# Routing rounds in three pieces, 128-partition edges, borrowed weight buffers and an earlier token gather in a fused attention and mixture-of-experts kernel

### What is the reference?

```python
# q, k, v, a_re, a_im: (4, 8, 768, 48).  Per step t, with a_n = a * min(|a|, 0.999) / (|a| + 1e-6):
S_re, S_im = ar * S_re - ai * S_im + k_t v_t^T, ar * S_im + ai * S_re
y[:, :, t] = einsum('bhd,bhde->bhe', q[:, :, t], S_re)
x = y as (3072 tokens, 384)
# routing: 8 experts, at most 384 tokens each
logits = x @ w_gate
for idx in argsort(-logits.flatten()):          # best score first
    tok, e = idx // 8, idx % 8
    if tok is free and expert e has room: assigned[tok] = e
# per expert e, for its tokens: relu(x @ w1[e]) @ w2[e]        w1 384 x 1024, w2 1024 x 384
# then for all tokens: ((x @ w_a) * (x @ w_b)) @ w_out         w_a, w_b 384 x 1536, w_out 1536 x 384
```

### Which lines change?

Constants: `NRAW` 2 to 10, `EARLY_LOWS` 4 to 5, new `LATE_LOWS` 4, `ROUTE_LAYERS`, `ROUTE_LAST` and `PIECES_AFTER`. A search round is now three pieces, with a cut between `compare` and the upper edge, so route r has 23. The second maximum is written to all four partition groups by four reduces, and both edges are then one operation on 128 partitions each. The 12 pieces of the wide weights have homes in `w1s` (four), `xg`, `a_sb`, `ab`, `osb` and `raw` (two); the last two pieces take the first two homes once their low parts are made, and are loaded once more into `raw`. Low parts: five by POOL in route 0, one per ask; three by VectorE behind `route_start` of route 1; four by POOL after expert 0's w1 and w2. VectorE waits for `tokens_sent` before that `route_start`. One w2 tile instead of two is gathered ahead of the tokens. `turn_x` goes tile by tile, each with its own semaphore.

```diff
-NRAW = 2
+NRAW = 10
-EARLY_LOWS = 4
+EARLY_LOWS = 5
+LATE_LOWS = 4
-ROUTE_LAYERS = (1, 4, 7, 10, 13)
-ROUTE_LAST = ((1, 0), (2, 0), (3, 1), (6, 1))
-PIECES_AFTER = (2, 2, 1, 1, 1, 1, 0, 1)
+ROUTE_LAYERS = (1, 4, 8, 12)
+ROUTE_LAST = ((0, 0), (2, 0), (3, 0), (4, 1), (7, 1))
+PIECES_AFTER = (1, 2, 2, 1, 1, 1, 1, 1)
...
-            step(v.tensor_reduce(highest, marks[:], AX.X, ALU.max))
-            step(v.transpose(most_rows[:], highest.broadcast_to([QUAD, QUAD])))
-            step(v.tensor_reduce(everywhere, most_rows[:], AX.X, ALU.max))
+            step(v.tensor_reduce(highest[one], marks[:], AX.X, ALU.max))
+            step(v.transpose(most_rows[:], highest[one].broadcast_to([QUAD, QUAD])))
             for q in quads:
-                ins = v.tensor_scalar(lows[q, i + 1:i + 2], everywhere, steps[one, i:i + 1], lows[one, i:i + 1],
-                                      ALU.mult, ALU.add)
+                ins = v.tensor_reduce(everywhere[q], most_rows[:], AX.X, ALU.max)
             step(ins)
+            step(v.tensor_scalar(lows[:, i + 1:i + 2], everywhere, steps[:, i:i + 1], lows[:, i:i + 1],
+                                 ALU.mult, ALU.add))
             if i + 1 < NSEARCH:
                 step(thresholds(v, i + 1))
                 yield n[1]
                 compare(v, i + 1, ask, alone)
+                yield n[1]
...
-            for q in quads if i + 1 == NSEARCH else (one,):
-                ins = v.tensor_scalar(upper[q, i + 1:i + 2], above_it, over, upper[one, i:i + 1], ALU.add, ALU.min)
-            step(ins)
+            step(v.tensor_scalar(upper[:, i + 1:i + 2], above_it, over, upper[:, i:i + 1], ALU.add, ALU.min))
...
+        for i in range(TT):
+            pe.wait_ge(x_gathered[i], after_moves("x_gathered", p))
+            for bank, ks in zip(x_banks, range(KT)):
                 mm = nc.tensor.transpose(bank[:, i * P:(i + 1) * P], xg[:, i, ks * P:(ks + 1) * P], ident[:])
-            mm.then_inc(s["x_turned"], 1)
+                if i == TT - 1:
+                    mm.then_inc(s["x_turned"], 1)
...
+    homes = [in_w1s[:, n, :] for n in range(4)] + [flat3(x) for x in (xg, a_sb, ab, osb)] + [raw[:, n, :] for n in range(2)]
+    homes += homes[0:2]
+    again = homes[8:10]
...
+            for i in range(NPIECE):
+                if i >= NRAW:
+                    sp.wait_ge(w_low, i - NRAW + 1)
+                load(i, homes[i], w_loaded[i % NRAW])
+            for n in range(2):
+                sp.wait_ge(w_low, NRAW - 2 + n + 1)
+                load(NRAW + n, again[n], w_reloaded[n])
...
             for i in range(EARLY_LOWS):
-                pool.wait_ge(s["asked"], after("asked", 0, 2 * i + 1))
+                pool.wait_ge(s["asked"], after("asked", 0, i + 1))
...
+            pool.wait_ge(w_high, NPIECE)
             gather_w1(pool, 0)
-            gather_w2(pool, 0, range(2))
+            gather_w2(pool, 0, range(1))
             gather_tokens(pool, 0)
-            gather_w2(pool, 0, range(2, FT1))
+            pool.sem_inc(tokens_sent, 1)
+            gather_w2(pool, 0, range(1, FT1))
             split_weights(0, 2)
-            for i in range(EARLY_LOWS, NPIECE):
-                piece_low(i)
+            for i in range(NPIECE - LATE_LOWS, NPIECE):
+                pool.wait_ge(w_low, i)
+                if i >= NRAW:
+                    pool.wait_ge(w_reloaded[i - NRAW], 16)
+                piece_low(i, again[i % 2])
...
+            dve.wait_ge(tokens_sent, 1)
             for _ in route_start(dve, 1):
                 pass
+            dve.wait_ge(w_low, EARLY_LOWS)
+            for i in range(EARLY_LOWS, NPIECE - LATE_LOWS):
+                dve.wait_ge(w_high, i + 1)
+                nc.vector.tensor_tensor(piece(i, 1), as_piece(homes[i]), piece(i, 0).bitcast(F32), ALU.subtract
+                                        ).then_inc(w_low, 1)
```

More of the change, by code:

```diff
@@ L1175, in experts @@
     marks = sb("marks", [QUAD, NTH])
-    most = sb("most", [QUAD, 4])
+    most = sb("most", [P, 4])
     most_rows = sb("most_rows", [QUAD, QUAD])
@@ L1211, in experts @@
     rt_step = sem("rt_step")
[L1213 to L1214 removed]
+    moved = {"x_gathered": 16, "w1_gathered": 16 * KT, "w2_gathered": 16 * FT1, "y_scattered": 16 * TT}
+    m_sem = {n: sem("m_" + n) for n in moved if n != "x_gathered"}
+    x_gathered = [sem(f"m_x_gathered{i}") for i in range(TT)]
+    tokens_sent = sem("tokens_sent")
     pool_pass = sem("pool_pass")
     w_loaded = [sem(f"w_loaded{i}") for i in range(NRAW)]
+    w_reloaded = [sem(f"w_reloaded{i}") for i in range(2)]
     w_high = sem("w_high")
@@ L1302, in route_vector @@
         n, step, ask, answer = route_counts(dve, r, START_STEPS, 1)
-        highest, everywhere, over, above_it = (most[0:QUAD, k:k + 1] for k in range(4))
+        highest, everywhere, over, above_it = (most[:, k:k + 1] for k in range(4))
         quads = [slice(q, q + QUAD) for q in range(0, P, QUAD)]
@@ L1357, in route_vector @@
         step(v.tensor_reduce(need[:], score[:], AX.X, ALU.add))
-        v.tensor_scalar(over, need[one, :], float(CAP), 1e6, ALU.is_ge, ALU.mult)
-        step(v.tensor_scalar(above_it, need[one, :], -1.0, float(CAP), ALU.mult, ALU.add))
-        v.tensor_scalar(need[one, :], above_it, over, None, ALU.add)
+        v.tensor_scalar(over, need[:], float(CAP), 1e6, ALU.is_ge, ALU.mult)
+        step(v.tensor_scalar(above_it, need[:], -1.0, float(CAP), ALU.mult, ALU.add))
+        v.tensor_scalar(need[:], above_it, over, None, ALU.add)
         step(v.tensor_scalar(full[:], count[:], float(CAP), None, ALU.is_ge))
@@ L1538, in _, with load, piece_low @@
         def _(sp):
[L1539 to L1548, removed]
+            def load(i, home, loaded):
+                sp.dma_start(as_piece(home), w_src[i % 2][:, :, columns(i)]).then_inc(loaded, 16)
+            for i in range(NPIECE):
[5 more added lines that the diff above has]
+                load(NRAW + n, again[n], w_reloaded[n])
         @block.gpsimd
         def _(pool):
[L1552 to L1555, removed]
+            def piece_low(i, home):
                 pool.wait_ge(w_high, i + 1)
-                nc.gpsimd.tensor_tensor(piece(i, 1), raw[:, n % NRAW, :, :], piece(i, 0).bitcast(F32), ALU.subtract
+                nc.gpsimd.tensor_tensor(piece(i, 1), as_piece(home), piece(i, 0).bitcast(F32), ALU.subtract
                                         ).then_inc(w_low, 1)
@@ L1653, in _ @@
                 act.wait_ge(w_loaded[i % NRAW], 16 * (i // NRAW + 1))
-                nc.scalar.copy(piece(i, 0), raw[:, i % NRAW, :, :]).then_inc(w_high, 1)
+                nc.scalar.copy(piece(i, 0), as_piece(homes[i])).then_inc(w_high, 1)
             w1_high(0, 0)
@@ L1745, in expert @@
                 next(pieces, None)
+                next(pieces, None)
                 hidden_low(p, 2)
                 next(pieces, None)
+                hidden_low(p, 3)
                 next(pieces, None)
-                hidden_low(p, 3)
+                next(pieces, None)
                 hidden_low(p, 4)
-                next(pieces, None)
                 next(pieces, None)
```

33 lines of the change are left out of this document (17 added, 16 removed).

### What did one profiled run look like?

The page is one execution under the profiler, slowest core; times in us unless marked ns, Lnnn a source line. Parts: engine busy times, 40 slices in busy tenths (PEclk is TensorE's granted clock), DMA queues, the critical chain, the costliest instruction groups (busy, mean ns, idle before and its releaser), DMA issues.

```text
span 1254.4 us, 37823 instructions
## 1 busy us (share of the span) xinstructions
PE 1105.4 (88%) x14683; PEld 1004.2 (80%) x14683; DVE 892.4 (71%) x1902; ACT 515.1 (41%) x961; POOL 589.8 (47%) x586
## 2 busy tenths in 40 slices
PE   2799999999999415799999999999999999999997
PEld 1577777777777314799889899899899899899996
DVE  5899999999998585964964864864864874874221
ACT  6677777777774113213213323323312322322421
POOL 5566666666665227652442442442442433433400
PEclk8899999999998656989999999999999999999999
DMA  6333333333333125130030030030030021021000
GB/s 120 68 79 85 85 84 85 84 82 82 82 82 83 51 61 198 59 119 20 13 107 19 6 106 25 6 105 26 6 104 28 0 94 44 0 94 44 13 7 19
DMA packets 170228, 77.59 MB, mean 62 GB/s; under 512 B 149456, under 2 KB 161744, under 8 KB 170192
## 3 DMA queue, kind: packets, MB, share of 16 engines
q1 hardware_dynamic: 159568, 42.49, 15.0%
q0 software_dynamic: 10624, 34.61, 8.6%
HBM read 67.65 MB, written 9.44 MB: 61 GB/s over the span
## 4 chain that ended last, share of the span: by engine, by line
PE 29%; DVE 24%; issue 9%; ACT 1%; another core or an unknown queue 1%; DVEq 0%; POOL 0%; DMA 0%; ACTq 0%; POOLq 0%
PE tb L1847 14%; PE acc L1522 3%; DVE slot L1272 3%; PE acc L1524 3%; PE acc L1523 3%; DVE lows L1315 3%; DVE slot L1398 2%; DVE ab L1767 1%; DVE upper L1326 1%; ACT ab_high L1685 1%; PE tb L1522 1%; PE tb L1524 1%; PE tb L1523 1%; DVE thr L1264 1%
## 5 line engine op out<-in xcount | busy, mean ns | idle before, releaser
L1767 DVE TENSOR_TENSOR ab<-tb,a_sb 128x384 f32<-128x384 f32 x96 | 53.4, 556 | 143.9 <-PE tb L1847 117.3
L1685 ACT CAST ab_high<-ab 128x384 fp32r<-128x384 f32 x96 | 49.3, 514 | 217.9 <-DVE ab L1767 212.5
L1563 POOL TENSOR_TENSOR w_low<-w1s,w_high 128x384 fp32r<-128x384 f32 x62 | 71.6, 1165 | 127.3 <-ACT w_high L1633 127.3
L1681 ACT COPY a_sb<-tb 128x384 f32<-128x384 f32 x96 | 46.1, 480 | 147.0 <-PE tb L1847 129.9
L1569 POOL TENSOR_TENSOR w_low<-w2s,w_high 128x384 fp32r<-128x384 f32 x64 | 73.5, 1148 | 67.3 <-ACT w_high L1642 67.0
L1522 PE MATMUL acc<-wo_high,ab_high 128*128 128x384 f32 x288 | 100.8, 350 | 0.3 <-DVE ab_low L1770 0.3
L1524 PE MATMUL acc<-wo_high,ab_low 128*128 128x384 f32 x288 | 98.6, 342 | 0.0
L1523 PE MATMUL acc<-wo_low,ab_high 128*128 128x384 f32 x288 | 98.4, 342 | 0.0
L1847 PE MATMUL tb<-x_high,wb_high 128*128 128x384 f32 x288 | 98.2, 341 | 0.0
L1770 DVE TENSOR_TENSOR ab_low<-ab,ab_high 128x384 fp32r<-128x384 f32 x96 | 55.1, 574 | 60.1 <-ACT ab_high L1685 51.9
L1847 PE MATMUL tb<-x_high,wa_high 128*128 128x384 f32 x288 | 97.9, 340 | 0.0
(11 more groups left out here) (287 smaller groups left out, 3256.4 us busy)
## 6 DMA issues: line engine op xcount, KB each, us to landing
a_re_in<-in_a_re SPq DMA_DIRECT2D x32, 192.0 KB, 3.1
a_im_in<-in_a_im SPq DMA_DIRECT2D x32, 192.0 KB, 3.7
qk<-in_q SPq DMA_DIRECT2D x26, 192.0 KB, 2.7
qk<-in_k SPq DMA_DIRECT2D x26, 192.0 KB, 3.2
vv<-in_v SPq DMA_DIRECT2D x48, 96.0 KB, 2.8
x_rows<-ysb SPq DMA_DIRECT2D x24, 192.0 KB, 2.7
w_raw<-in_moe_w_a SPq DMA_DIRECT2D x10, 384.0 KB
w_raw<-in_moe_w_b SPq DMA_DIRECT2D x10, 384.0 KB
```

The lines of the kernel that those rows point to most:

```text
L1563: nc.gpsimd.tensor_tensor(w1p[1][:, f % NW1, :, :], w1_tile(f), w1p[0][:, f % NW1, :, :].bitcast(F32), ALU.subtract).then_inc(s["w1_low"], 1)
L1685: nc.scalar.copy(abp[0][:, f % 2, :], ab[:, f % 2, :]).then_inc(s["ab_high"], 1)
L1767: nc.vector.tensor_tensor(ab[:, f % 2, :], tb[(2 * f + 1) % 4][:, 0:CAP], a_sb[:, f % 2, :], ALU.mult).then_inc(s["ab_made"], 1)
```

### How fast was the old version?

| | |
|---|---|
| median of 3 runs | 1246.96 us (1242.74 to 1247.54) |
| the profiled execution | 1256.4 us, span 1254.4 us |
| busy: TensorE, VectorE, ScalarE, POOL | 1105.4, 892.4, 515.1, 589.8 us |
| attention | to about 420 us |
| route 0, until the first matmul of expert 0 | 421.45 to 488.60 us |
| last expert, without routing | from about 1163 us |

### What was predicted before the run?

Bound: the uncovered first route and TensorE's waits on VectorE, attention being full and untouched. 4.1 (Part 1 and Part 2) + 24.9 + 4.6 + 5.5 = 39.1 us off 1246.96 gives 1208; forecast 1198 to 1217, 8 in 10 1198 to 1230.

### Did it help?

The kernel now needs 2.5% less time.

The changed kernel takes 1214.4 us (1213.5 to 1215.9, 4 runs) against 1245.9 for the kernel before on the same chip: ratio 0.975, 95% interval 0.973 to 0.978, 31.5 us faster. 1208 was predicted, 39.1 us faster. So the two profiles show 11.5 us more than the medians do, and that is the first thing to explain.

The account below looks back on a forecast made before the run.

Parts of the forecast that it names:

- Part 3: Search beside the layers in later experts: shorter, spread VectorE chain removes TensorE's waits; 3.55 us an expert, 24.9 for seven.
- the slot wait: TensorE's wait for the slot matrix in each expert's products: 0.6 us, expected to become 0.5 us early.
- Part 4: Experts 1 and 4, 96.9 us each: slot ready earlier, so VectorE's longer stall no longer costs the clock; 4.6 us.
- Part 1: Uncovered route of expert 0: cheaper search rounds, last upper edge and `score` bring token numbers 4.9 us earlier.
- Part 2: Token numbers to expert 0's first matmul: VectorE's wait and queued work make TensorE start 0.85 us later than before.
- w2 is covered: Beginning of expert 0: moving one more w2 gather behind the tokens costs nothing, w2 being needed only later.
- Part 5: Expert 0: four POOL pieces instead of eight beside the products, ending the 4.78 us sure_p wait; 5.5 us (0 to 7).
- A: Rival, chance 0.22: waits move within products 0 to 3, half of Part 3 and Part 4 lost; 1223 us.
- C: Rival, chance 0.04: VectorE's 4.45 us hole moves in front of the ask for `before` in every expert; 1254 us.
- B: Rival, chance 0.07: the beginning gives nothing, pieces take 1.8 us each and POOL's hit x2's low; 1218 us.
- D: Rival, chance 0.03: searches wait as before because pieces run in another order than read; 1241 to 1250 us.
- E: Rival, chance 0.07: better than 1198 us, x's gain at expert 0's start shows and no small waits are left.

Follow-up runs that it names:

- the second profile: The kernel before, without an edit, profiled once more: 1247.0 us, span 1244.9 us.

### Why was the prediction right, and where it was off?

Direction and mechanism held, and the time lies in the stated range, 6.4 us above the number. Here are the parts, with the second profile as "before":

- **Part 3, the experts.** 3.55 us were forecast for each; it was 3.0 (93.48 to 90.45), 18.2 us for experts 1 to 6. The length named as the sign, 90.5 us, was met, but by luck: 3.55 off the 94.3 of the rows is 90.7, and the true start was 0.8 shorter. The mis-sized term is the slot wait: 0.6 us and the overlap lost with it were read from an execution in which VectorE paused. What remains at `before` was forecast as 0.3 and is 0.4; the experiment that moved it shows that it was worth 0.6.
- **Part 4, the two long experts.** 4.6 us were credited, and nothing was there to win: no other profile has such experts. This is the step that failed. Parts 3 and 4 together credited 7 x 0.7 + 4.6 = 9.5 us to that pause, more than the 7.6 us by which 39.1 exceeds 31.5. "The parts are waits and need no scaling" was the wrong sentence: the profiled execution was 9.4 us above the median, and it had to be asked which of its waits made it so.
- **Part 1, route 0.** 4.9 us forecast, 3.5 measured (52.7 to 49.2 from the first reduce to the token numbers). The reduces cost 0.19 each, not 0.10, near the upper bound of 0.21: 0.25 us a round, 1.25 for five instead of 2.65. `Score` gave its 1.44, the last edge its 0.8.
- **Part 2, the beginning of expert 0.** The first matmul was forecast 15.3 us after the token numbers; it came after 12.4. The wait for `tokens_sent` ends after 2.05 us, not 4.9, because POOL's semaphore is raised while the third operation has not yet begun (470.82 against 472.57). And "w2 is covered" was wrong: the second ReLU hangs on the w2 gather at 18.7, against 20.9 in the second profile before and 19.3 in the first. So this part gained 0.6 to 2.2 us where a loss of 0.85 stood. Parts 1 and 2 make 4.0 us against the first profile (4.1 forecast, by errors of opposite sign) and 5.7 against the second.
- **Part 5, expert 0.** Its length was forecast as about 92.5 us and is 92.9. Beyond the 3.0 us of every expert it gained 4.9, where 5.5 stood. That fits in size, but the forecast put it down to POOL's pieces alone: with the old search the fewer pieces take 3.3 us and leave 2.1 at sure_p, and only with the wider spread is that wait gone. The charge for the four pieces was 1.7; leaving them out gave 1.4.
- **The rest.** The two loads through freed buffers and the wait for twelve high parts cost nothing (ScalarE's last high part is made at 437, the gather starts at 462). Attention ended 1.7 to 1.9 us earlier although nothing in it changed; over the profiles its end lies between 419.3 and 422.4, also for kernels with the same attention, and no experiment was aimed at it.

Of the rivals, A is real but did not come true: it is what the spread does without the edges (0.9 us for ab_low). C rested on the long pause and falls with it. B did not come true, since the beginning and expert 0 both gained. D did not either: the searches no longer wait as before. E (below 1198) did not. Its premise, the gain in x behind VectorE, is real: with x low first the first matmul comes 2.6 us earlier, but then POOL's low part of w2 takes 2.4 of the 3.7 us back.

### What carries over to other kernels?

When a profiled execution is longer than the median, take a second profile before crediting a change with a wait, and distrust most a wait whose releaser is nothing in the program. A chain that is interleaved with another engine can be made shorter or be spread out, and the two add up: either edit alone gave 12 us here, and undoing the edges in the changed kernel cost 11.3. When such a schedule is nearly full, look for the one ask without slack and move its answer. Price a wait by the length of the window and not by the list: 0.4 us in the list was 0.6 us per expert and 5 us in the whole time, and 0.3 us in the list was 1.1 where three matmuls waited one by one.

### What did the runs show of the hardware?

- Four independent 32x32 reduces on VectorE take 0.75 us, 0.19 each, hardly less than chained ones (0.21).
- A descriptor operation on POOL takes 0.94 to 1.02 us in all the 851 cases in these traces that lie beside no tensor_tensor of VectorE with two SBUF inputs (or share less than 0.1 us with one). Of the 917 that lie beside one, 351 take no longer either, and the rest up to 2.48. What decides which are stretched was not settled.
- A semaphore that POOL raises behind an indirect DMA is seen before that DMA's descriptor operation has begun: 470.82 against 472.57.
